# Reordering transfers, closing passes and state updates in a chunked mLSTM with two feed-forward blocks

### What does this kernel compute?

```python
# attention, for each batch, head and step t
m_new  = max(f + m, i);  f_stab = exp(f + m - m_new);  i_stab = exp(i - m_new)
C = f_stab * C + i_stab * outer(v, k);   n = f_stab * n + i_stab * k
y = sigmoid(o) * (C @ q) / max(abs(n . q), 1)
# block 1: x is 3072 x 320, w1 and w2 are 320 x 1024, w3 is 1024 x 1024, w_out is 1024 x 320
x = ((x @ w1) * (x @ w2)) @ w3 @ w_out
# block 2: w1, w2, w3 are 320 x 768, w_out is 768 x 320
out = max(max(x @ w1, x @ w2), x @ w3) @ w_out
```

### What does the change do?

Only the order of instructions changes. Weight pieces 3, 4 and 5 are issued ahead of chunk 0's state stacking and of the `e_s` loads, and pieces 12 and 13 ahead of the last three `ship`. In the other chunks `bring_n` comes ahead of `stack_state`, `send_r` ahead of `bring_y`, and the gate loads move into the block 1 stretch of the chunk before. `keep` goes from between the two sides of a hidden pair to behind them, in chunk 0 at every step and in the others at step 1. ScalarE gates at step 1 of block 2 instead of 2 and makes all of `x_hi` at step 4; VectorE does `x_opening` at step 3, `x_whole` at step 4 and `x_lo` at step 5.

```diff
--- before.py
+++ after.py
@@ -509,14 +509,6 @@
                             sp.dma_start(f32(xT[half * REM + a:half * REM + z, u, 1, :]),
                                          r_d[c, h].partition_broadcast(z - a)).then_inc(x_in[u], 16)
 
-            def bring_x(c):
-
-                bring_gates(c)
-                bring_n(c)
-                bring_y(c)
-                send_r(c)
-                bring_r(c)
-
             def stack_state(c):
 
                 sp.wait_ge(s["c_lo"], c + 1)
@@ -572,41 +564,53 @@
             def body(c, last_stored):
                 first = isinstance(c, int) and c == 0
                 if not first:
+                    bring_n(c)
                     stack_state(c)
-                    bring_x(c)
+                    send_r(c)
+                    bring_y(c)
+                    bring_r(c)
                 for k in range(2):
                     load_quad(c + 1, k)
                     load_values(c + 1, k)
-                    load_fading(c + 1, k)
+                    if first:
+                        for n in loads_beside[k]:
+                            load_piece(n)
                 if first:
                     stack_state(c)
-                    for k in range(2):
-                        for n in loads_beside[k]:
-                            load_piece(n)
-                elif last_stored:
+                for k in range(2):
+                    load_fading(c + 1, k)
+                if last_stored:
                     store_group(c - 1)
                 for k in range(2, QUADS):
                     load_quad(c + 1, k)
                     if k >= 3:
                         ship(c + 1, k - 3)
                         load_fading(c + 1, k - 1)
+                    if k == 4:
+                        bring_gates(c + 1)
                     load_values(c + 1, k)
                     if first:
                         for n in loads_beside[k]:
                             load_piece(n)
+                if first:
+                    for n in loads_behind[:2]:
+                        load_piece(n)
                 ship(c + 1, QUADS - 3)
                 load_fading(c + 1, QUADS - 1)
                 ship(c + 1, QUADS - 2)
                 ship(c + 1, QUADS - 1)
-                if isinstance(c, int) and c == 0:
-                    for n in loads_behind:
+                if first:
+                    for n in loads_behind[2:]:
                         load_piece(n)
             body(0, False)
             with sp.Fori(1, CHUNKS - 2) as c:
                 body(c, True)
             body(CHUNKS - 2, True)
             c = CHUNKS - 1
-            bring_x(c)
+            bring_n(c)
+            send_r(c)
+            bring_y(c)
+            bring_r(c)
             store_group(CHUNKS - 2)
             sp.wait_ge(s["end_rem"], 1)
             sp.dma_start(out[c, 2 * P:MODEL, :], o_s[0:REM, 2, :]).then_inc(s["o_out"], 16)
@@ -845,7 +849,7 @@
             def hidden_pair(c, i, keeping):
                 for side in range(2):
                     n = 2 * i + side
-                    if side == 1 and keeping:
+                    if side == 1 and keeping and i > 1 and not (isinstance(c, int) and c == 0):
                         keep(c + 1, i - 1)
                     if n < 2:
                         if not isinstance(c, int) or c > 0:
@@ -854,6 +858,8 @@
                         ring_freed(pe, c, n - 2)
                     model_product(ring[n % 2], ab_hi, ab_lo, ab_rem, ab_cols(side, i), xT,
                                   *((s["x_hi"], s["x_ok"], 3 * c) if n == 0 else ())).then_inc(s["ring_full"], 1)
+                if keeping and (i == 1 or isinstance(c, int) and c == 0):
+                    keep(c + 1, i - 1)
 
             def block1_out(c, i):
                 q = hidden(c, i)
@@ -1243,14 +1249,12 @@
                     hidden_hi(c, AB_TILES + j)
                     if more and j == 0 and not final(c + 1):
                         c_hi(c + 1)
-                    if more and j == 2:
+                    if more and j == 1:
                         for u in range(3):
                             x_gate(c + 1, u)
-                    if more and j == 3:
-                        x_hi(c + 1, 0)
-                        x_hi(c + 1, 1)
                     if more and j == 4:
-                        x_hi(c + 1, 2)
+                        for u in range(3):
+                            x_hi(c + 1, u)
                 act.wait_ge(s["acc_full"], 4 * c + 3)
                 wait(act, s["o_out"], 16 * 3 * c)
                 if isinstance(c, int) and c == 0:
@@ -1549,13 +1553,12 @@
                     if more and j == 3:
                         for u in range(3):
                             x_opening(c + 1, u)
+                    if more and j == 4:
                         for u in range(3):
                             x_whole(c + 1, u)
-                    if more and j == 4:
-                        x_lo(c + 1, 0)
-                        x_lo(c + 1, 1)
                     if more and j == 5:
-                        x_lo(c + 1, 2)
+                        for u in range(3):
+                            x_lo(c + 1, u)
                 dve.wait_ge(s["rem_tmp"], 2 * c + 2)
                 dve.tensor_tensor(o_s[0:REM, 2, :], acc[2][0:REM, :], o_s[0:REM, 2, :],
                                   ALU.add).then_inc(s["end_rem"] if final(c) else s["o_ok"], 1)
```

### Where does the old version spend its time?

The page is one execution under the profiler, slowest core; times in us unless marked ns, Lnnn a source line. Parts: engine busy times, 40 slices in busy tenths (PEclk is TensorE's granted clock), DMA queues, the critical chain, the costliest instruction groups (busy, mean ns, idle before and its releaser), DMA issues.

```text
span 718.9 us, 10857 instructions
## 1 busy us (share of the span) xinstructions
PE 668.4 (93%) x3427; PEld 545.8 (76%) x3427; DVE 413.1 (57%) x696; ACT 288.6 (40%) x581; POOL 117.0 (16%) x163
## 2 busy tenths in 40 slices
PE   8989399976999999999998999999999999999997
PEld 6887287765778877778887778887788877788786
DVE  7676487754557663557662566763566664422423
ACT  2764555432355432355432264532265523222311
POOL 4432123131213200213200212200112100000000
PEclk9999799998999999999999999999999999999999
DMA  7886477255355405344405445505444431100001
GB/s 240 289 218 170 95 183 200 56 169 155 77 141 142 118 31 161 104 140 138 119 27 162 104 121 142 130 17 169 103 126 134 114 101 46 36 1 0 1 1 36
DMA packets 54453, 81.21 MB, mean 113 GB/s; under 512 B 6138, under 2 KB 29882, under 8 KB 54418
## 3 DMA queue, kind: packets, MB, share of 16 engines
q1 hardware_dynamic: 53906, 80.06, 40.7%
q10 hardware_dynamic: 512, 0.70, 0.3%
HBM read 69.96 MB, written 7.55 MB: 108 GB/s over the span
## 4 chain that ended last, share of the span: by engine, by line
PE 66%; DVE 12%; DMA 7%; issue 5%; SPq 5%; ACT 3%; DVEq 0%; ACTq 0%
PE ring L708 41%; PE acc L708 16%; PE ybank L708 4%; SPq L526 3%; PE sbank L708 3%; DMA stage<-in_wab 2%; DMA n_all<-n_d 2%; PE tbank L708 2%; ACT gm L1042 1%; DVE x_raw L1361 1%; DVE hid L1421 1%; DMA qk_s<-in_qkT 1%; DMA stage<-in_wmax 1%; DVE c_part L1315 1%; DVE x1T L1525 1%
## 5 line engine op out<-in xcount | busy, mean ns | idle before, releaser
L708 PE MATMUL ring<-x1T,mx_hi 128*128 128x512 f32 x432 | 155.5, 400 | 20.4 <-DVE hid L1417 12.8
L708 PE MATMUL ring<-xT,ab_hi 128*128 128x512 f32 x384 | 139.7, 404 | 0.0
L1042 ACT ACTIVATE gm<-hid 128x512 fp32r<-128x512 f32 x84 | 53.0, 632 | 199.7 <-DVE hid L1421 138.5
L708 PEld LDWEIGHTS ring<-x1T,mx_hi 128*128 128x128 f32 x432 | 82.2, 190 | 44.4 <-DVE hid L1417 13.2
L663 POOL TENSOR_TENSOR decay_s<-decay_s,causal 128x512 f32<-128x512 f32 x41 | 54.6, 1331 | 347.4 <-DMA qk_s<-in_qkT 336.7
L708 PE MATMUL acc<-gm,wp 128*128 128x512 f32 x384 | 97.5, 396 | 0.0
L1402 DVE TENSOR_TENSOR gm<-hid,gm 128x512 fp32r<-128x512 f32 x84 | 60.3, 718 | 64.4 <-ACT gm L1042 64.4
L708 PE MATMUL ring<-x1T,mx_lo 128*128 128x512 f32 x216 | 85.2, 394 | 0.0
L708 PEld LDWEIGHTS acc<-gm,wp 128*128 128x128 f32 x384 | 71.7, 188 | 16.7
L708 PEld LDWEIGHTS ring<-xT,ab_hi 128*128 128x128 f32 x384 | 72.5, 189 | 13.8 <-ACT xT L1042 0.2
L1042 ACT ACTIVATE left<-ring 128x512 f32<-128x512 f32 x84 | 49.7, 592 | 72.4 <-PE ring L708 72.4
(11 more groups left out here) (175 smaller groups left out, 942.0 us busy)
## 6 DMA issues: line engine op xcount, KB each, us to landing
qk_s<-in_qkT SPq DMA_DIRECT2D x40, 480.0 KB
decay_s<-phi_d SPq DMA_DIRECT2D x41, 256.0 KB, 4.2
vn_s<-in_vn SPq DMA_DIRECT2D x48, 84.0 KB, 3.5
w_raw<-in_w3T SPq DMA_DIRECT2D x7, 512.0 KB, 5.3
e_s<-e_d SPq DMA_DIRECT2D x40, 82.0 KB
y_d<-y_t SPq DMA_DIRECT2D x40, 80.0 KB
out_y<-stage SPq DMA_DIRECT2D x11, 256.0 KB, 2.2
xT<-r_d SPq DMA_DIRECT2D x35, 80.0 KB
```

The source lines that it names most:

```text
L708: return pe.matmul(o, l, r, start=start, stop=stop)
L1042: return act.activation(o, i, ACT.Copy)
```

### What were the times without the change?

| | |
|---|---|
| time, median of 3 runs | 720.75 us (720.41 to 725.36) |
| profiled execution: time, span | 720.6 us, 718.9 us |
| TensorE (PE) busy | 668.4 us, 93% |
| VectorE (DVE), ScalarE (ACT), GpSimd (POOL) busy | 413.1, 288.6, 117.0 us |
| mean granted TensorE clock | 0.985 |
| granted clock, PE busy: 60 to 97 us | 0.86, 23.10 of 37 us |
| the same: 162 to 196 us | 0.90, 26.45 of 34 us |
| the same: 252 to 304 us | 1.00, 48.72 of 52 us |
| the same: 304 to 360 us | 1.00, 55.25 of 56 us |

### Faster or slower?

Change in run time: -4.5%.

The changed kernel takes 689.95 us (median of 4 runs, 689.19 to 690.22), the kernel before 721.88 us beside it (4 runs, 720.41 to 725.36). The ratio is 0.9549, with a 95% interval from 0.9511 to 0.9587: 31.9 us less by the medians. The profiled execution took 689.19 us.

A forecast was written before the change was run, and what follows sets the result against it. The prediction took TensorE to bound the kernel. Its terms, 9 + 1.5 + 11 + 3 + 4 + 3 = 31.5 us, less 3 us for other waits, gave 692 us, range 684 to 705 us.

The forecast's parts named there:

- TensorE bounds the kernel: Whole kernel: TensorE is busy 668.4 of 718.9 us; only its idle time and following lower-clock stretches can be won back.
- The weight pieces: Chunk 0: issued ahead of the `e_s` load and state transfers, pieces start earlier, winning 9 us plus 1.5 us for clock.
- The deduction of 3 us for other waits: Taken off the sum because some gain turns into other waits, VectorE's weight splitting in chunk 0 above all.
- The normalisers: VectorE's waits before the normalisers, 6.43 us in chunk 1: `bring_n` first wins 11 us, plus 3 us for the clock.
- The later `keep`: Waits behind `sc_s`, 6.4 us: a product side covers the wait, winning about 3 us.
- The spread passes: Waits behind ScalarE's copy `left`, 7.5 us, where `x_hi` waits for bunched 1.89 us passes: spreading wins about 4 us.
- The other side: Chunk 0's state queues behind weights, `send_r` holds up loads, later `keep` delays VectorE 1 us a step: about 725 us.

### Why was the prediction right, and where its terms were off?

**The main cause of the gain** is the order of one in-order queue. SyncE issued urgent, small or early-possible transfers behind others that waited. Taken alone, the weight pieces ahead of chunk 0's state and `e_s` loads gave 15.9 of the 31.9 us (706.47 against 722.36 us); with everything else of the change kept, putting the chunk's closing transfers back in the old order cost 8.9 us (698.84 against 689.95 us). The rest is `keep` behind the hidden pair, 5.4 us alone (716.91 us), and the spread passes, which no run moved alone. These parts overlap and are not meant to add up exactly.

**TensorE bounds the kernel, and only its idle time and slow clock can be won: right.** Idle time fell by 26.4 us and busy time by 5.0 us, which together are the 31.4 us between the spans of 718.9 and 687.5 us. The forecast was 28.5 us and 692 us; 689.95 us came.

**The weight pieces, forecast at 9 + 1.5 us: right in mechanism, too small.** The step was that the pieces' late issue holds up ScalarE and through it TensorE. In the changed kernel they were issued 10.5 us earlier (55.12 for 65.61 us), and moving them alone gave 15.9 us. The forecast counted block 1 of chunk 0 alone, which gave 9.4 us there with the clock. It had no term of its own for block 2 of chunk 0, whose first pieces were moved too and which became 4.9 us shorter. In the full change block 1 of chunk 0 gained only 6.3 us. The deduction of 3 us for other waits named VectorE's splitting; what came was the next quad's keys and queries, 11.21 us from issue to landing, for which TensorE waited 4.6 us. They had been late before, unseen behind the late piece: the load issued right behind them took 15.0 us to land before the change and 11.2 us after it.

**The normalisers, forecast at 11 + 3 us: too large.** The step was that VectorE stands before the late normalisers, so that issuing their load first wins back TensorE's 12.8 us of waits for its `hid` passes. They did vanish in the changed kernel, though 1.35 us of them stood behind the splitting of the state and not behind the normalisers. But with the normalisers' load alone moved first the kernel took 714.58 us, 7.8 us less: those waits fell from 12.8 to 1.4 us while the ones behind ScalarE's copy `left` rose from 7.5 to 12.2 us, since the gates and the spread reciprocals were late behind it. The step that failed is to take the wait named in the row as the price of its cause: removing the last arrival uncovers the one before. Nor is `bring_n` first what does it in the full change: with it put back behind the state, and `send_r` behind `bring_y`, the kernel took 691.73 us, only 1.8 us more, which is not clear of the noise. With the four gate loads out of the way VectorE waits 3.4 us instead of about 6.5 us, and in chunks 1 to 3 TensorE did not notice 3.4 us. With the gates' place and the step of `x_gate` put back as well the time was 698.84 us. Counted as one job, these edits took 11.3 us out of the blocks 2 of chunks 0 to 3 and gave back part of it in block 1 of chunk 0.

**The later `keep`, forecast at 3 us: right in mechanism, probably too small.** That a product side covers TensorE's wait behind `sc_s` held: with `keep` moved alone these waits no longer show. It gave 5.4 us, with an interval of 2.8 to 7.6 us: 1.0 us in each of chunks 1 to 3, 1.6 us in block 1 of chunk 0, and the rest is no more than what the medians scatter by. In chunk 0 of the full change it is worth nothing measurable: with it undone there the kernel took 690.76 us.

**The spread passes, forecast at 4 us: not run alone, and not shown to give anything.** The kernel with weights, `keep` and passes changed but the old closing order takes 698.84 us, 23.1 us under the kernel before; weights and `keep` alone gave 15.9 + 5.4 = 21.3 us. The 1.8 us between the two are less than the intervals of these times. The waits behind `left` fell from 7.5 to 3.6 us. The three passes were moved, not shortened: TensorE still waits about 1 us in each of chunks 0 to 2, now behind `x_whole` and `x_hi` at step 4.

**The other side, chunk 0's state behind 1.5 MB of weights and `send_r` holding up the loads, about 725 us: did not come.** In the changed kernel TensorE has no wait for the stacked state. The wait that came near it, 4.6 us for the next quad's keys and queries, is not shown to be the weights': their last piece had landed at 65.6 us, before the keys were issued at 67.25 us. `send_r` was issued at 251.14 us, directly behind the state, with the next quads' loads from 261.23 us on, 21 us before chunk 2 began.

The total came out within 2.1 us, and that is in part luck, since none of the three terms that were measured alone came out at its size: alone they gave 15.9, 7.8 and 5.4 us where 10.5, 14 and 3 us were forecast, so that the shortfall on the weights and `keep` covered the surplus on the normalisers.

### What carries over to other kernels?

In an in-order issue queue, look for transfers whose data are ready early but that stand behind one that waits, and for large loads ahead of a small one on which the bounding engine's chain hangs; moving them takes no engine's time, and here the two moves measured 15.9 and 8.9 us of 722 us. A wait row names only the last arrival: before pricing its removal, look up when the next inputs of the same step land, since part of the wait goes over to them. And an engine off the bound may wait some microseconds for nothing: here, in chunks 1 to 3, 3.4 us of VectorE's waiting cost TensorE no time and 6.4 us cost it 1.5 to 1.6 us. So two edits that each take a few microseconds off the same wait can be worth little more together than one of them alone, and undoing one of them does not show what the pair is worth.

### What did the runs show of the hardware?

**VectorE passes were stretched by GpSimd's.** In the changed kernel `x_whole` runs beside GpSimd's masking, which now comes earlier. Its passes before and after, by line (min, median and max ns of one):

```profile
L1366 DVE TENSOR_TENSOR x_raw<-x_raw,xT x15: 679/681/684, 179.8 to 610.0; 128x512 f32<-128x512 f32 x15
```

```profile
L1370 DVE TENSOR_TENSOR x_raw<-x_raw,xT x15: 684/687/1793, 166.3 to 585.1; 128x512 f32<-128x512 f32 x15
```

GpSimd's timeline in the changed kernel:

```profile
271.40 1.35 POOL L667 TENSOR_TENSOR decay_s<-decay_s,causal 128x512 f32<-128x512 f32 x1 [1.63 <-DMA qk_s<-in_qkT]
```

The three passes of `x_whole` that begin at 271.53 us take 3.25 us instead of 1.88 us. The first takes 1.78 us instead of 0.68 us and ends 0.56 us behind the mask, which began ahead of it and ends at 272.75 us; the second, beside later GpSimd passes, takes 0.94 us. In the same way splitting the state, `c_part`, took 3.09 us at 150.96 us in the kernel before, beside a GpSimd pass from 150.22 to 152.63 us, and 1.55 us in the changed kernel. The Trainium skill (SBUF — State Buffer, SBUF: two separate sides) says that a VectorE instruction with two SBUF inputs and a GpSimd instruction that reads SBUF take turns on a shared pair of ports, which is held for the whole instruction; both cases agree with it. In chunks 3 and 4, where the three passes took 1.89 us, TensorE did not wait for `left`; in chunks 0 to 2 it waited about 1 us each. But in the kernel before it waited 1.0 us for `left` in each of chunks 1 to 3 with no pass stretched, so the stretch is not the only way to such a wait. No run took the masking away, so the price is read from these cases alone.

**The clock behind a wait.** After its 4.6 us wait in the changed kernel TensorE ran at a granted clock of 0.50, the lower level of 1.2 GHz:

```profile
82.00:85.00 3.00, 3.00 (x18) 2.90 (x18) 2.27 (x3) 1.76 (x3) 1.62 (x2) 0.50 0.09 30
```

After the 6.3 us wait of the kernel before, the next 24 matmuls took 7.25 us, where the same 24 at full clock, behind the wait in chunk 1, took 5.77 us: 1.5 us on top of the wait. But a wait of 1.9 us in chunk 2 of the kernel before was followed by nearly the same, 7.37 us for 24 matmuls, and one of 2.6 us in the kernel with the weights alone by no fall of the clock, so the length of the last wait does not settle it.
